# Gate sums behind the row list, a third row buffer and another order of the attention units in an attention and two-layer mixture-of-experts kernel

### What is the reference?

```python
out_d = sm_attn(q_d, k_d, v_d)            # q, k, v averaged over groups of 4 positions
out_up = np.repeat(out_d, factor, axis=2)
mask = np.abs(pos[:, None] - pos[None, :]) < factor
...
return (out_up + out_local)               # then x = its 2304 rows of 512

logits = x @ w_gate                       # layer 1 and layer 2, each with its own weights
e_idx = np.argmax(logits, axis=1)
gate_w = softmax(logits)[np.arange(N), e_idx]
eom = 1.0 / (1.0 + np.exp(-(x @ w_output_gate)))   # layer 1 only
for e in range(E):
    mask = e_idx == e
    h = np.maximum(x[mask] @ w1[e], 0.0)
    out[mask] = gate_w[mask, None] * eom[mask, e, None] * (h @ w2[e])
```

### What was edited?

The names list sets another order of units and turns tiles earlier in it; the q ring has 11 tiles, not 10. Finished rows have three buffers, and two probability buffers share memory with two others. In the first layer the sums of the gates move from before the ranks to behind the row list and the first weight split (`weigh_gates`), the same in the second; ScalarE makes the first exponential before its weight split and no longer waits for the saved rows there. In the last layer the row numbers of the output are copied before the wait for the output tile.

```diff
-    RAW, WINDOWS, QT = 3, 4, 10
+    RAW, WINDOWS, QT, OUTS = 3, 4, 11, 3
-        names = ("p00 p01:5 p02 p03:6 l0:7 l1:8 p10:9 l2:10 p11 l3:11 p12:12 p13 l4:13 p20 l5:14 p21 l6:15 p22 l7:16 "
-                 "p23 l8:17 p30 l9 p31 l10 p32 l11 p33 l12 l13 l14 l15 l16 l17").split()
+        names = ("p00:5 p01:6 p02:7 p03:8 l0:9 l1:10 l2 p10:11 l3:12 p11 p12 p13:13 l4:14 l5:15 p20:16 l6:17 p21 l7 "
+                 "p22 l8 p23 l9 p30 l10 p31 l11 p32 l12 p33 l13 l14 l15 l16 l17").split()
...
-        probT = [sb_early(f"probT{i}", [KS, H, P]) for i in range(2)]
+        turned = [sb_early(f"turned{i}", [HALF, H * P]) for i in range(2)]
+        probT = [buf[0:KS, :].rearrange("p (h n) -> p h n", h=H) for buf in turned]
+        dprobT = [buf[:, 0:4 * SD].rearrange("p (s c n) -> p s c n", s=2, c=2) for buf in turned]
-        dprobT = [sb_early(f"dprobT{i}", [HALF, 2, 2, SD]) for i in range(2)]
-        x_out = [sb_early(f"x_out{i}", [P, DM]) for i in range(2)]
+        x_out = [sb_early(f"x_out{i}", [P, DM]) for i in range(OUTS)]
...
-            for t in range(RAW + 1):
+            for t in order.first:
                 load_raw(t)
             load_v4(0)
-            for t in range(RAW + 1, RAW + len(order.first)):
+            for t in range(len(order.first), len(order.first) + RAW):
                 load_raw(t)
...
                 def store(j):
-                    pool.wait_ge(y_ev, j + 2)
-                    pool.sem_inc(pool_step, 1)
                     if layer == 0:
+                        pool.wait_ge(y_ev, j + 2)
+                        pool.sem_inc(pool_step, 1)
                         g.dma_start(y_rows[bass.ds(j * P, P), :], y_sb[:, :]).then_inc(y_stored, 16)
                     else:
                         if not isinstance(j, int):
                             pool.wait_ge(y_stored, j * 16)
                         g.tensor_copy(dst_now[:, 0:1], dst_list[:, bass.ds(j, 1)]).then_inc(dst_ready, 1)
                         pool.wait_ge(dst_ready, j + 1)
+                        pool.wait_ge(y_ev, j + 2)
                         pool.sem_inc(pool_step, 1)
...
             def rows_out(i):
                 act.wait_ge(x_tr, i + 1)
-                if i >= 2:
-                    act.wait_ge(x_saved[i % 2], 16 * (i // 2))
-                a.activation(x_out[i % 2][:, :], psum[:, ps_x, :], ACT.Copy).then_inc(x_copy, 1)
+                if i >= OUTS:
+                    act.wait_ge(x_saved[i % OUTS], 16 * (i // OUTS))
+                a.activation(x_out[i % OUTS][:, :], psum[:, ps_x, :], ACT.Copy).then_inc(x_copy, 1)
...
             act.wait_ge(l_copy, TOK_TILES)
-            act.wait_ge(x_saved[0], 8 * TOK_TILES)
-            act.wait_ge(x_saved[1], 8 * TOK_TILES)
...
-                if layer == 0:
-                    split_high(0, 0, 0)
                 act.wait_ge(shifted, layer + 1)
                 a.activation(flat(expd, T), flat(r_a, T), ACT.Exp).then_inc(exp_done, 1)
                 if layer == 0:
-                    act.wait_ge(z_ready, 1)
-                    a.activation(r_col[:, 3, 0:T], r_col[:, 3, 0:T], ACT.Exp, scale=-1.0).then_inc(z_done, 1)
+                    split_high(0, 0, 0)
                     split_high(1, 0, 0)
...
                 x_high(0)
+                if layer == 0:
+                    act.wait_ge(z_ready, 1)
+                    a.activation(r_col[:, 3, 0:T], r_col[:, 3, 0:T], ACT.Exp, scale=-1.0).then_inc(z_done, 1)
                 tile(0)
...
-                dve.wait_ge(exp_done, layer + 1)
-                chain.link(w.tensor_reduce(total, by_tile(expd, T), X_AXIS, ALU.add))
-                chain.link(w.tensor_scalar(total, total, 1e-9, None, ALU.add))
-                chain.link(w.reciprocal(gt, total))
-                if layer == 0:
-                    chain.link(w.tensor_tensor(by_tile(z_all, T), hot, logits[:, 0:T, E:2 * E], ALU.mult))
-                    w.tensor_reduce(z, by_tile(z_all, T), X_AXIS, ALU.add).then_inc(z_ready, 1)
-                else:
+                if layer == 1:
                     chain.link(w.tensor_scalar(place[:, :, E:E + 1], taken[:, 0:NTILE].unsqueeze(2), -float(P * P),
                                                float(P * P), ALU.mult, ALU.add))
...
+                def weigh_gates():
+                    dve.wait_ge(exp_done, layer + 1)
+                    chain.link(w.tensor_reduce(total, by_tile(expd, T), X_AXIS, ALU.add))
+                    chain.link(w.tensor_scalar(total, total, 1e-9, None, ALU.add))
+                    chain.link(w.reciprocal(gt, total))
+                    if layer == 0:
+                        chain.link(w.tensor_tensor(by_tile(z_all, T), hot, logits[:, 0:T, E:2 * E], ALU.mult))
+                        w.tensor_reduce(z, by_tile(z_all, T), X_AXIS, ALU.add).then_inc(z_ready, 1)
...
                 else:
                     split_after(0, rest + 2, planned=0)
                     split_after(1, rest + 1, planned=0)
+                weigh_gates()
                 x_in_out(0)
```

More of the change, by code:

```diff
@@ L261, in attention_moe @@
         v_in = [sem(f"v_in{r}") for r in range(WINDOWS)]
-        x_saved = [sem(f"x_saved{r}") for r in range(2)]
+        x_saved = [sem(f"x_saved{r}") for r in range(OUTS)]
         order = Order()
@@ L455, in _ @@
                 if layer == 0:
-                    pool.wait_ge(x_saved[0], 8 * TOK_TILES)
-                    pool.wait_ge(x_saved[1], 8 * TOK_TILES)
+                    for saved in x_saved:
+                        pool.wait_ge(saved, 16 * (TOK_TILES // OUTS))
                     pool.wait_ge(rest_zero, 16)
@@ L547, in rows_out @@
                 act.wait_ge(x_tr, i + 1)
-                if i >= 2:
-                    act.wait_ge(x_saved[i % 2], 16 * (i // 2))
-                a.activation(x_out[i % 2][:, :], psum[:, ps_x, :], ACT.Copy).then_inc(x_copy, 1)
+                if i >= OUTS:
+                    act.wait_ge(x_saved[i % OUTS], 16 * (i // OUTS))
+                a.activation(x_out[i % OUTS][:, :], psum[:, ps_x, :], ACT.Copy).then_inc(x_copy, 1)
                 act.wait_ge(x_copy, i + 1)
-                act.dma_start(x_rows[i * P:(i + 1) * P, :], x_out[i % 2][:, :]).then_inc(x_saved[i % 2], 16)
+                act.dma_start(x_rows[i * P:(i + 1) * P, :], x_out[i % OUTS][:, :]).then_inc(x_saved[i % OUTS], 16)
             def logits_out(i):
```

### Where does the old version spend its time?

How to read it: one execution, slowest core, us unless ns; L and a number is a source line. 1 busy time by engine, 2 the same in 40 slices (tenths; PEclk the granted TensorE clock), 3 DMA queues, 4 the chain that set the end, 5 groups by cost and what they waited for, 6 DMA issues and landing times. The chain is left out here.

```text
span 860.7 us, 16066 instructions
## 1 busy us (share of the span) xinstructions
PE 745.9 (87%) x4833; PEld 607.1 (71%) x4834; DVE 501.3 (58%) x984; ACT 348.4 (40%) x466; POOL 184.7 (21%) x203
## 2 busy tenths in 40 slices
PE   3578898984499998999898997399999999999993
PEld 2457677874378877878776875268888888888872
DVE  5567565652875888778878785861343631564210
ACT  2345453343252454445544444112434643565311
POOL 1455563440011101111111110001211211222111
PEclk9879785796589999999999999569999999999998
DMA  9968821246393355444555360151154551653110
GB/s 170 174 133 178 172 72 53 59 158 243 123 332 120 134 165 200 134 146 146 174 191 180 113 207 30 52 188 38 47 219 143 180 183 37 213 179 113 38 37 16
DMA packets 101285, 118.13 MB, mean 137 GB/s; under 512 B 63231, under 2 KB 67839, under 8 KB 101120
## 3 DMA queue, kind: packets, MB, share of 16 engines
q1 hardware_dynamic: 90256, 88.22, 35.4%
q0 software_dynamic: 7200, 22.55, 7.3%
q10 hardware_dynamic: 3792, 6.87, 2.2%
HBM read 100.58 MB, written 18.09 MB: 138 GB/s over the span
## 5 line engine op out<-in xcount | busy, mean ns | idle before, releaser
L780 DVE TENSOR_TENSOR w_lo<-staged,w_hi 128x1024 f32 (+1 forms) x128 | 148.1, 1220 | 38.4 <-ACT w_hi L592 37.4
L1210 PE MATMUL psum<-w_hi,hid_hi 128*128 128x512 f32 x352 | 142.2, 404 | 7.5 <-DVE hid_lo L929 6.4
L1210 PE MATMUL psum<-w_hi,hid_lo 128*128 128x512 f32 x352 | 138.4, 393 | 0.0
L1210 PE MATMUL psum<-w_lo,hid_hi 128*128 128x512 f32 x352 | 137.8, 391 | 0.0
L1187 PE MATMUL psum<-w_hi,x_hi 128*128 128x512 f32 x352 | 118.1, 417 | 16.4 <-DVE x_lo L923 15.9
L592 ACT ACTIVATE w_hi<-staged 128x1024 f32 (+1 forms) x128 | 124.7, 1049 | 13.9 <-issue 10.4
L929 DVE TENSOR_TENSOR hid_lo<-psum,hid_hi 128x1024 fp32r<-128x1024 f32 x44 | 53.9, 1225 | 125.9 <-ACT hid_hi L640 123.7
L640 ACT ACTIVATE hid_hi<-psum 128x1024 fp32r<-128x1024 f32 x44 | 45.1, 1026 | 194.0 <-PE psum L1197 194.0
L1187 PE MATMUL psum<-w_lo,x_hi 128*128 128x512 f32 x352 | 113.1, 403 | 0.0
L940 DVE CUSTOM_DVE_ANT_0 psum<-y_sb,wg 128x512 f32<-128x512 f32 x168 | 110.6, 720 | 4.1 <-issue 4.1
L1187 PE MATMUL psum<-w_hi,x_lo 128*128 128x512 f32 x352 | 112.4, 401 | 0.0
(11 more groups left out here) (178 smaller groups left out, 918.1 us busy)
## 6 DMA issues: line engine op xcount, KB each, us to landing
staged<-in_moe_w SPq DMA_DIRECT2D x128, 512.0 KB, 5.1
y_rows<-y_sb POOLq DMA_DIRECT2D x22, 256.0 KB, 2.3
v<-in_v SPq DMA_DIRECT2D x8, 576.0 KB
x_rows<-x_out ACTq DMA_DIRECT2D x18, 256.0 KB, 3.3
q_raw<-in_q SPq DMA_DIRECT2D x16, 256.0 KB, 5.0
k_raw<-in_k SPq DMA_DIRECT2D x16, 256.0 KB, 4.9
v_win<-in_v SPq DMA_DIRECT2D x28, 140.0 KB
wg<-in_w_gate_t ACTq DMA_DIRECT2D x1, 2048.0 KB, 7.6
```

The costliest lines, as they stand in the source:

```text
L780: w.tensor_tensor(w_lo[:, at], staged[:, c * PIECE:(c + 1) * PIECE], w_hi[:, at].bitcast(F32), ALU.subtract).then_inc(lo_done[half], 1)
L1210: ins = m.matmul(psum[:, 5, :], x[:, i, :], wt[:, o:o + DM], start=(i == 0 and x is hid_hi and wt is w_hi), stop=(i == KF - 1 and x is hid ...
```

### How long did it take before?

| what | value |
|---|---|
| median of 3 runs | 859.58 us (858.41 to 862.1) |
| profiled execution, its own time | 862.33 us |
| its span | 860.7 us |
| TensorE busy | 745.9 us (87% of the span) |
| VectorE, ScalarE, GpSimd busy | 501.3, 348.4, 184.7 us |
| mean granted TensorE clock | 0.912 |
| DMA share in 22 to 45 us, 45 to 100 us | 1.05, 0.79 |

### What was predicted before the run?

Bound by TensorE's in-order attention queue to about 206 us, VectorE's first row list to 231, then TensorE's products: 859.6 - 10 - 1.5 - 5.2 + 0.7 - 0.4, about 843 us, range 832 to 852.

### Did it help?

Run time went down by 1.6%.

The changed kernel took 846.09 us (844.8 to 848.55), the kernel before beside it 860.46 us: a ratio of 0.9842, 95% interval 0.9811 to 0.9872, or 13.6 us by the ratio (0.0158 x 860.46). It is 1.6% faster, inside the range of 832 to 852 us and 3 us over the forecast of 843.

A forecast was written before the change was run, and what follows sets the result against it.

The forecast's parts named there:

- Three waits for pooled keys: Attention: first pooled scores of three batches wait 3.48, 3.45 and 3.21 us for just-turned tiles; earlier turns remove these 10.1 us.
- the clock might give back a little: Attention after the waits: granted clock is 0.74 from 100 to 150 us; shorter idle times may return a little, unsized.
- Early turns: Attention: early turns pull loads forward while DMA engines are full, costing 2 to 3 us; at worst 20 us, giving 863 us.
- The gate sums: First layer's start: ranks read at 210 us instead of about 215.1, no longer behind the sums; 5.2 us gained.
- The second layer: Second layer's start: sums moved behind the weight split delay the low part of x; 0.7 us lost.
- The third row buffer: Last rows: they waited 2.48 us for a transfer to free one of two buffers; 1.5 us gained.
- The early copy: End of the last layer: copying row numbers early takes about 0.4 us off.

The follow-up runs named there:

- the first four experiments: Changed kernel with old order 857.29 us, late turns 852.92, gate sums back 849.98; kernel before with 12 filling transposes 857.89. Kernel before beside them: 861.05 us.

### Why was the prediction right?

The main cause of the gain is the attention order, and about half of that or more is TensorE's clock, not the time of the waits themselves. With the old order of units, turns and first loads put back the kernel took 857.29 us (ratio to the kernel before 0.9959, the whole change 0.9842): 10.1 of the 13.6 us, some 7 to 13 by the intervals.

- **Three waits for pooled keys, 10.1 us, were to go, the clock might give back a little, and loads were to cost 2 to 3 us, together 10 us: the sum was right, the split was not.** The waits did go: the three first pooled scores start without idle time. But TensorE's idle time up to the last gate logits fell from 46.6 to 42.6 us only, as waits for turned tiles (by 4.7 us), for GpSimd's probabilities (3.4) and for row copies (1.6) came in their place. Its busy time for the same 2040 matmuls fell from 159.3 to 147.9 us. That this is the clock, and that filling the waits gets at least a part of it back, was tried by itself: with the old order and its waits kept, but the waits filled with 26 transposes that nobody reads, the kernel was 0.69% faster (interval 0.35 to 1.03%), 5.9 us (3.0 to 8.8; 3.7 by the medians), and its median granted clock 0.926 against 0.916. In its profile the attention's own 2040 matmuls were busy for 148.5 us instead of 159.3, with idle time and filling together as before. With 12 transposes, half of the filling, it was 0.46% faster.

  So the mis-sized terms are the waits, worth 3 to 4 us of idle time instead of 10, and the clock behind them, which the sum leaves 2 to 3 us: by the filling it is worth 4 to 6 of the order's 10 us, by the profile of the run with the old order 4 of 7, by the profiles before and after 11 of 15. That 10 was forecast and 10.1 measured is luck. Nor are the waits all that lets the clock fall: with only the first loads put back in the changed kernel, and none of the three waits, the profiled execution had 162.5 us of busy time in the attention.

  Between the first scores of the first and the last unit of batch 3 the rows stand side by side. The windows view of the kernel before and of the changed one:

```profile
131.60:161.30 29.70, 29.60 (x326) 24.76 (x326) 15.06 (x26) 11.08 (x20) 9.34 (x9) 0.58 0.20 54
```

```profile
123.00:146.30 23.30, 20.12 (x327) 17.03 (x328) 15.72 (x27) 11.25 (x21) 10.88 (x10) 0.93 0.27 74
```

  The same matmuls are busy for 29.60 us at a granted clock of 0.58 and for 20.12 at 0.93, and this stretch stands behind the 3.21 us wait of the kernel before. It is the widest gap of the profiles: with the old order back the clock of this stretch was 0.85, behind a wait of 2.08 us. The levels are 1.2 and 2.4 GHz. The Trainium skill (TensorE: Matmul & The Clock Gate, What's actually happening) says that the throttled clock is the default and that activity releases it; the filling, which adds activity and removes no wait, agrees.

- **Early turns were to starve on loads, 2 to 3 us.** They did not: TensorE waited 8.7 us for raw keys before and 6.5 us in all after. Tile 4, loaded ahead of the pooled values, is turned at 17.8 us and not at 25.2. With late turns in the new order the kernel took 852.92 us, so early turns are worth 4 to 7 us (by the ratios, whose intervals touch, or the medians); how the rest divides between units and loads was not settled, as the run with the old loads (ratio 0.987, 0.9812 to 0.9928) was too wide.

- **The gate sums, moved behind the row list, were to bring the ranks 5.2 us sooner in the first layer: measured 5.2 in the pair, but not all from the move, and not all of it reached TensorE.** From the first maximum of the logits to the ranks read it took 9.27 us before (205.88 to 215.15) and 4.06 after (190.48 to 194.54). With the sums put back in the changed kernel it took 6.0 us there, so the move alone is worth 2.0 us by that trace, and 2.4 to 3.9 us of the time (the intervals of the two kernels overlap, so the times alone do not show it). The other 3 us were ScalarE's wait for the last saved rows, which stood ahead of the exponential. The prediction saw that the sums waited for the exponential, and not what the exponential waited for. The last row store took 5.4 us in the kernel before, beside a weight stream of some 400 GB/s, and 2.3 us in the changed one, where that stream ended as the store began. So it is in every profile: the store took 2.0 to 2.3 us in the four with the new order of units, where the stream had ended or was ending by then, 5.4 to 5.9 us in three with the old order, beside the stream, and 3.8 us in the fourth, the kernel before with its waits filled whole, where the stream ended within the store. The shorter store therefore goes with the order of units, not with the move of the sums; with the old order the move takes ScalarE's longer wait off the path as well. The DMA views from 203 and from 188 us, issue, size and us to landing:

```profile
GB/s 412 398 415 404 404 404 138 25 6 0 0 0 0 0 0 0 0 0 0 0 0 0 0 0 0 0 23 0 11 0 130 316 401 362 299 384 424 379 401 209
...
x_rows<-x_out ACTq DMA_DIRECT2D x1, 256.0 KB, 5.4
```

```profile
GB/s 285 167 288 3 0 0 0 0 0 0 0 0 0 0 0 0 0 0 0 24 0 0 0 12 97 303 370 188 255 218 267 340 413 431 382 231 0 0 30 170
...
x_rows<-x_out ACTq DMA_DIRECT2D x1, 256.0 KB, 2.3
```

  The Trainium skill (DMA: Bandwidth & Descriptors, Queues, rings and completion order) says that a DMA engine takes turns between its queues packet by packet; the slower store beside the stream agrees, and no run here isolates it.

  The layer's first product gained less: counted from the first maximum it started 24.87 us later in the kernel before (230.75) and 22.85 us later in the changed one (213.33). That is only 2.0 us sooner, because the first gather took 7.4 us instead of 4.3.

- **The second layer, a loss of 0.7 us: measured 0.56.** From the transposed rows to the first product it took 2.62 us before (557.79 to 560.41) and 3.18 after (541.13 to 544.31).

- **The third row buffer, 1.5 us: measured 1.2.** ScalarE's idle time before the last row copy fell from 2.48 us, for a transfer, to 1.27, for TensorE's transposes at the low clock. No run isolates the buffer: in the kernel before with its waits filled whole, which has two, the same idle time was 1.27 us as well.

- **The early copy, 0.4 us: measured 0.85.** From the end of the last scaled tile to the issue of the last scatter it took 1.72 us before (850.29 to 852.01) and 0.87 after (833.33 to 834.20).

The forecast sum was 16.4 us and the time fell by 13.6. The order gave 10.1 us (forecast 10). All the rest together gave 3.5: that is what the kernel with only the old order put back keeps over the kernel before (ratio 0.9959, 2.0 to 5.2 us by its interval), where 6.4 were forecast. So what was missing lies there. In the traces the second layer's loss, the buffer and the copy are each within half a microsecond of their forecast, which leaves the first layer's start; the longer first gather is 3.1 us of it in the profiled pair, and whether it is also the difference between the medians stays open.

### What carries over to other kernels?

A short wait of TensorE can cost clock as well as its own length, here 4 to 6 us for three waits of 3.2 to 3.5 us: ask what the granted clock does in the tens of microseconds behind it, and compare the busy time of the same matmuls in both traces before the idle time. To price the clock alone, leave the wait, fill it with matmuls that nobody reads, and compare several executions, since one profile can show a clock that the next does not. Before an operation is charged for a delay, look at what its input waited for: here more than half of a delay laid on the sums was a store that landed late.

### What did the runs show of the hardware that was not expected?

- The clock varies between executions of one kernel. The kernel before, beside the first four experiments, took 863.3 to 863.7 us in its three executions at a mean granted clock of 0.898, and 857.9 to 859.5 us in its three at 0.916. One profile of either kernel is therefore a draw. With the new order and late turns three of six executions lay at 0.909 to 0.911. With early turns (the changed kernel, and it with the gate sums or the old loads put back) one of twelve lay at 0.912 and the others at 0.922 to 0.934, so early turns seem to make a low clock rarer and do not rule it out. That one, with the old loads, took 855.06 us, the other three of its kernel 844 to 849 us.
- The first gather of the first layer, from GpSimd's issue to TensorE's transpose, took 4.3 us in the profile of the kernel before and 6.3 to 8.2 us in the seven others, two of which are the kernel before but for the filled waits (7.1 and 6.3). In all seven its issue took 2.2 us and not 1.16. So the changed kernel's 7.4 us are likely no cost of the change; why the one profile was quicker stays open.
